# Splitting 13 kept weight blocks of a fused retention + MoE + MLP kernel during the first routing

## The edit

The 13 kept blocks are loaded and split during round 0's route. Per half block (26 in all): ScalarE copies the raw half to the high part; TensorE adds the identity times raw (float32) and minus the identity times high (fp32r) in one PSUM bank; ScalarE copies the sum to the low part. TensorE's products are placed between the steps of the route. Round 0 then streams only its other 11 blocks, whose low parts VectorE makes; GpSimd makes no low parts, and builds 5 of the 24 one-lane tables in place of 6. The raw buffers are now loaded from the end of the retention on. The 40 filler matmuls ahead of the first transposes become 20, behind a wait for the last kept half, with 10 more behind each group of transposes.

```diff
@@ -293,10 +298,8 @@
         expert = sbuf(ctx, "expert", [P, 2], I32)
         ones_f = sbuf(ctx, "ones_f", [P, NT])
 
-        WA_RING, WB_RING, A_RING, X_RING, SOFT_RING = 3, 5, 3, 3, 3
+        WA_RING, WB_RING, A_RING, SOFT_RING = 3, 5, 3, 3
         KEPT = 13
-        w_raw = sbuf(ctx, "w_raw", [P, X_RING, WCH])
-        kept = sbuf(ctx, "kept", [P, KEPT, 4, BANK], F32R)
         wa_hi = sbuf(ctx, "wa_hi", [P, WA_RING, BANK], F32R)
         wa_lo = sbuf(ctx, "wa_lo", [P, WA_RING, BANK], F32R)
         wb_hi = sbuf(ctx, "wb_hi", [P, WB_RING, BANK], F32R)
...
@@ -310,11 +313,15 @@
         a_lo = sbuf(ctx, "a_lo", [P, A_RING, CAP], F32R)
         soft = sbuf(ctx, "soft", [P, SOFT_RING, CAP])
 
+        kept = sbuf(ctx, "kept", [P, KEPT, 4, BANK], F32R)
+        w_raw = sbuf(ctx, "w_raw", [P, X_RING, WCH])
+
         S_BANK, STATE_BANK = 0, 5
         Y_BANKS = (4, 6, 7)
         ROUTE_BANK = 7
         ACC, WORK, N_WORK = 0, 4, 3
         SPAN = 65536.0
+        POOL_LANES = range(0, NT, 5)
         BIG = 1.7e38
         N_SUM = 4
         PER_SUM = NT // N_SUM
...
@@ -324,7 +331,7 @@
         per_ring = per_round - KEPT
 
         def streamed(s):
-            return s < total and (s < per_round or s % per_round < per_ring)
+            return s < total and s % per_round < per_ring
 
         plan = moe_plan(E, FE, FM, KD, LAG, AHEAD, X_RING, streamed)
...
@@ -417,8 +424,8 @@
 
 
 
-        stream_order = [s for s in range(total) if streamed(s)]
-        stream_at = {s: n for n, s in enumerate(stream_order)}
+
+        N_HALF = 2 * KEPT
 
         def ring_turn(s):
             r, i = divmod(s, per_round)
...
@@ -428,13 +435,23 @@
             r, i = divmod(turn, per_ring)
             return r * per_round + i
 
+        def load_turn(s):
+            return KEPT + ring_turn(s)
+
         def weights_split(w, s, layer):
-
-            n = stream_at[s if streamed(s) else s % per_round]
-            if n < per_round:
-                w.wait_ge(wb_split if layer else wa_split, n + 1)
+            i = s % per_round
+            if i >= per_ring:
+                w.wait_ge(kept_split, 2 * (per_round - 1 - i) + layer + 1)
             else:
-                w.wait_ge(wb_split_dve if layer else wa_split_dve, n - per_round + 1)
+                w.wait_ge(wb_split if layer else wa_split, ring_turn(s) + 1)
+
+        def kept_half(m):
+            step, layer = KEPT - 1 - m // 2, m % 2
+            return (w_raw[:, m // 2 % X_RING, layer * BANK:(layer + 1) * BANK],
+                    kept[:, step, 2 * layer, :], kept[:, step, 2 * layer + 1, :])
+
+        def kept_bank(m):
+            return WORK + m % N_WORK
 
         def weights(s, layer):
             i = s % per_round
...
@@ -445,7 +462,7 @@
             return wb_hi[:, ring_turn(s) % WB_RING, :], wb_lo[:, ring_turn(s) % WB_RING, :]
 
         def raw_half(s, layer):
-            return w_raw[:, stream_at[s] % X_RING, layer * BANK:(layer + 1) * BANK]
+            return w_raw[:, load_turn(s) % X_RING, layer * BANK:(layer + 1) * BANK]
 
         def io_free(w, r, j):
...
@@ -485,6 +502,9 @@
             load_qk(2)
             load_qtab(2)
             load_kv(2)
+            def load_raw(n, src):
+                e.dma_start(w_raw[:, n % X_RING, :], src).then_inc(ld_raw[n % X_RING], 16)
+
             for n in range(NT + 1):
                 if n >= 1:
                     m = n - 1
...
@@ -495,21 +515,27 @@
                     load_kv(n + RING - 1)
                     if n + RING - 1 < NCH:
                         load_qtab(n + RING - 1)
+                elif n < NT:
+                    load_raw(n - (NT - RING + 1), w_mlp[FM - 1 - (n - (NT - RING + 1))])
                 if n == 0:
                     e.dma_start(gate_cols[:].rearrange("p e d -> p (e d)"), gate_c.partition_broadcast(P)).then_inc(ld_gate, 16)
+            for n in range(RING - 1, KEPT):
+                w.wait_ge(kept_summed, 2 * (n - X_RING + 1))
+                load_raw(n, w_mlp[FM - 1 - n])
             reg = {}
-            for n, s in enumerate(stream_order):
+            for turn in range(E * per_ring):
+                s, n = ring_step(turn), load_turn(ring_step(turn))
                 r, i = divmod(s, per_round)
                 if i == 0:
                     w.wait_ge(expert_named, r + 1)
                     reg[r] = e.value_load(expert[0:1, r % 2:r % 2 + 1], min_val=0, max_val=E - 1)
                     e.nop().then_inc(expert_taken, 1)
-                if n < X_RING:
-                    w.wait_ge(logits_done, 1)
+                if turn < X_RING:
+                    w.wait_ge(kept_summed, 2 * (n - X_RING + 1))
                 else:
-                    weights_split(w, stream_order[n - X_RING], 1)
-                src = w_expert[reg[r], i] if i < FE else w_mlp[i - FE]
-                e.dma_start(w_raw[:, n % X_RING, :], src).then_inc(ld_raw[n % X_RING], 16)
+                    weights_split(w, ring_step(turn - X_RING), 0)
+                    weights_split(w, ring_step(turn - X_RING), 1)
+                load_raw(n, w_expert[reg[r], i] if i < FE else w_mlp[i - FE])
             for j in range(TJ):
                 w.wait_ge(st_out[j], 16 * E)
...
@@ -593,7 +619,19 @@
                 if n - 2 in GATE_ON_PE:
                     gate_turn(n - 2)
 
-            made = {"hits": 0, "tally": 0, "edges": 0, "slots": 0}
+            made = {"hits": 0, "tally": 0, "halves": 0}
+
+            def kept_lows(n):
+
+                for m in range(made["halves"], made["halves"] + n):
+                    raw, high, _ = kept_half(m)
+                    w.wait_ge(kept_high, m + 1)
+                    w.wait_ge(negated, 1)
+                    if m >= N_WORK:
+                        w.wait_ge(kept_split, m - N_WORK + 1)
+                    e.matmul(psum[:, kept_bank(m), :], ident, raw, start=True, stop=False)
+                    e.matmul(psum[:, kept_bank(m), :], minus[:], high, start=False, stop=True).then_inc(kept_summed, 1)
+                made["halves"] += n
 
             def search_sums(alone):
                 for i in range(8):
...
@@ -605,6 +643,7 @@
                                 mm = e.matmul(psum[:, ROUTE_BANK, j * E * PER_SUM:(j + 1) * E * PER_SUM], ones[:],
                                               hits[:, j, :, g * PER_SUM:(g + 1) * PER_SUM], start=g == 0, stop=g == N_SUM - 1)
                         mm.then_inc(hits_summed, 1)
+                        kept_lows(1)
                     yield
                     if not alone:
                         count_named(3 * E)
...
@@ -619,11 +658,14 @@
                 if r < E - 1:
                     if r == 0:
                         w.wait_ge(logits_done, 1)
+                        kept_lows(1)
                     yield
                     yield from search_sums(r == 0)
                     yield from search_sums(r == 0)
                     yield
                     count_named(E)
+                    if r == 0:
+                        kept_lows(2)
                     yield
                 else:
                     yield
...
@@ -633,15 +675,19 @@
                 e.matmul(psum[:, ROUTE_BANK, 32:34], before[:], edge_bf[:], start=True, stop=False, skip_group_check=True)
                 e.matmul(psum[:, ROUTE_BANK, 33:34], ones[:], edge_bf[:, 0:1], start=False, stop=True,
                          skip_group_check=True).then_inc(edges_summed, 1)
+                if r == 0:
+                    kept_lows(4)
                 yield
                 yield
                 yield
                 w.wait_ge(slots_made, 2 * (r + 1))
-                w.wait_ge(pool_lanes, NT // 4)
+                w.wait_ge(pool_lanes, len(POOL_LANES))
                 for t in range(NT):
                     mm = e.matmul(psum[:, ROUTE_BANK, 64:70], one_lane[:, t, :], slot_val[:, t].rearrange("p a v -> p (a v)"),
                                   start=t == 0, stop=t == NT - 1)
                 mm.then_inc(slots_summed, 1)
+                if r == 0:
+                    kept_lows(N_HALF - made["halves"])
                 yield
 
             def turn_tokens(r, ks):
...
@@ -655,6 +701,8 @@
                     mm = e.transpose(psum[:, b, j * P:(j + 1) * P], rows_io[:, j, k * P:(k + 1) * P], ident)
                     if j == TJ - 1:
                         mm.then_inc(tokens_turned, 1)
+                    if r == 0 and k == KD - 1:
+                        keep_busy(10, ROUTE_BANK - 1)
 
             def three(o, lh, ll, rh, rl, start, stop):
                 e.matmul(o, lh, rh, start=start, stop=False, skip_group_check=True)
...
@@ -713,7 +761,8 @@
             routing = {r: route(r) for r in range(1, E)}
             for _ in range(2):
                 next(routing[1])
-            keep_busy(40, ACC)
+            w.wait_ge(kept_split, N_HALF)
+            keep_busy(20, ROUTE_BANK - 1)
             turn_tokens(0, range(KD))
             for what, *of in plan:
                 if what == "route":
...
@@ -762,6 +811,20 @@
```

(75 more changed lines are left out.)

## What the kernel has to compute

```python
# retention: q, k, v of 4 x 8 x 768 x 64
for t in range(S):
    state = gamma[None, :, None, None] * state + np.einsum('bhd,bhe->bhde', k[:, :, t], v[:, :, t])
    y[:, :, t] = scale * np.einsum('bhd,bhde->bhe', q[:, :, t], state)
x = y.transpose(0, 2, 1, 3).reshape(3072, 512)
# MoE: N = 3072, D = 512, E = 8, F = 1024, cap = N // E = 384
logits = x @ w_gate
for idx in np.argsort(-logits.flatten()):      # greedy: best (token, expert) first
    tok, e = (int(idx) // E, int(idx) % E)
    if assigned[tok] >= 0 or counts[e] >= cap: continue
    assigned[tok] = e; counts[e] += 1
for e in range(E):
    out[assigned == e] = np.maximum(x[assigned == e] @ w1[e], 0.0) @ w2[e]
# dense MLP: d_ff = 2048
h = out @ w_in
return (np.maximum(h, 0.0) + np.log1p(np.exp(-np.abs(h)))) @ w_out
```

## Baseline

| what | value |
|---|---|
| median of 3 | 1057.59 us (1056.81 to 1059.22) |
| the profiled execution | 1060.45 us, span 1058.7 us |
| PE busy | 986.0 us (93%) |
| PEld busy | 897.6 us (85%) |
| DVE busy | 752.6 us (71%) |
| ACT busy | 502.1 us (47%) |
| POOL busy | 220.1 us (21%) |
| mean granted TensorE clock | 0.963 of full speed |

### Its profile

One profiled execution on the slowest core, in us unless ns is written; L12 is line 12 of the kernel. 1 busy time (PEld: TensorE's weight loads), 2 busy tenths in 40 slices (PEclk: granted clock), 3 DMA queues, 4 the chain that ended last, 5 costly groups with the idle time before them and its releaser, 6 DMA issues.

```text
span 1058.7 us, 16786 instructions
## 1 busy us (share of the span) xinstructions
PE 986.0 (93%) x6057; PEld 897.6 (85%) x6057; DVE 752.6 (71%) x2486; ACT 502.1 (47%) x1025; POOL 220.1 (21%) x195
## 2 busy tenths in 40 slices
PE   7999833898889999999999999999999999999997
PEld 7999723797779988998899889988998899989996
DVE  2899878779979768976896689768976744364321
ACT  1465600346653546354635463545354545464543
POOL 3799903645521001100110011001100110011001
PEclk9999955899989999999999999999999999999999
DMA  9888402433334003400340034003400351034000
GB/s 355 285 287 284 145 1 73 136 96 104 100 131 148 1 32 98 150 1 29 103 149 1 24 107 150 1 20 112 150 1 13 117 162 48 1 90 129 1 1 30
DMA packets 30275, 102.29 MB, mean 97 GB/s; under 512 B 3952, under 2 KB 4080, under 8 KB 30064
## 3 DMA queue, kind: packets, MB, share of 16 engines
q1 hardware_dynamic: 26352, 88.63, 25.4%
q0 software_dynamic: 3840, 12.59, 3.6%
HBM read 88.62 MB, written 12.58 MB: 96 GB/s over the span
## 4 chain that ended last, share of the span: by engine, by line
PE 71%; DVE 16%; POOL 7%; ACT 2%; issue 2%; DMA 1%; SPq 0%; POOLq 0%; DVEq 0%
PE psum L660 22%; PE psum L662 21%; PE psum L661 21%; POOL product L1203 4%; DVE hits L927 3%; DVE tally L931 2%; POOL kdec L1193 1%; POOL qdec L1189 1%; DVE wa_lo L1119 1%; PE psum L548 1%; PE psum L605 1%; DVE soft L1139 1%; DVE cand L954 1%; DVE wb_lo L1122 1%; DVE base L934 1%
## 5 line engine op out<-in xcount | busy, mean ns | idle before, releaser
L1139 DVE SCALAR_TENSOR_TENSOR soft<-psum,soft 128x384 f32<-128x384 f32 x128 | 71.1, 555 | 125.7 <-ACT soft L824 125.4
L660 PE MATMUL psum<-mT_hi,kept 128*128 128x384 f32 x416 | 147.2, 354 | 4.2 <-DVE soft L1139 4.2
L662 PE MATMUL psum<-mT_hi,kept 128*128 128x384 f32 x416 | 141.4, 340 | 0.0
L661 PE MATMUL psum<-mT_lo,kept 128*128 128x384 f32 x416 | 141.2, 339 | 0.0
L1226 POOL DMA_INDIRECT rows_io<-x_rows,tok x24 | 24.8, 1032 | 485.3 <-DVE tok L1105 480.3
L662 PE MATMUL psum<-kept,a_lo 128*128 128x512 f32 x312 | 123.8, 397 | 0.0
L661 PE MATMUL psum<-kept,a_hi 128*128 128x512 f32 x312 | 123.6, 396 | 0.0
L660 PE MATMUL psum<-kept,a_hi 128*128 128x512 f32 x312 | 121.9, 391 | 1.7 <-DVE a_lo L1131 1.7
L820 ACT ACTIVATE soft<-psum 128x384 f32<-128x384 f32 x128 | 62.8, 491 | 124.7 <-PE psum L662 124.0
L830 ACT CAST a_hi<-soft 128x384 fp32r<-128x384 f32 x128 | 65.7, 513 | 103.2 <-DVE soft L1139 103.0
L660 PE MATMUL psum<-xT_hi,wa_hi 128*128 128x384 f32 x256 | 89.9, 351 | 1.0 <-DVE xT_lo L1112 1.0
(11 more groups left out here) (158 smaller groups left out, 2307.3 us busy)
## 6 DMA issues: line engine op xcount, KB each, us to landing
w_raw<-w_expert SPq DMA_DIRECT2D x64, 512.0 KB, 3.6
chunk<-qkv SPq DMA_DIRECT2D x48, 512.0 KB, 5.9
w_raw<-w_mlp SPq DMA_DIRECT2D x37, 512.0 KB, 3.5
x_rows<-row SPq DMA_DIRECT2D x24, 256.0 KB, 2.7
gate_cols<-gate_c SPq DMA_DIRECT2D x1, 2048.0 KB, 16.8
qtab<-c_qtab SPq DMA_DIRECT2D x5, 256.0 KB, 8.9
mask<-c_mask SPq DMA_DIRECT2D x1, 512.0 KB, 5.5
rows_io<-x_rows,tok POOLq DMA_INDIRECT x24, 3.5
```

Of the source, the lines that this page charges most:

```text
L660: e.matmul(o, lh, rh, start=start, stop=False, skip_group_check=True)
L661: e.matmul(o, lh, rl, start=False, stop=False, skip_group_check=True)
L662: return e.matmul(o, ll, rh, start=False, stop=stop, skip_group_check=True)
L1139: e.scalar_tensor_tensor(out=q, in0=psum[:, work_bank(("step", s)), 0:CAP], scalar=0.0, in1=q, op0=ALU.max, op1=ALU.add).then_inc(soft_don ...
```

## Forecast, written ahead of the run

TensorE was taken to bound the rounds. Round 0's minus 19, plus 1 for the last halves and minus 1 for first products, with search steps' plus and minus 4, gave about minus 19: likeliest 1039 us, 8 in 10 between 1030 and 1050.

## On the chip

Run time went down by 1.5%.

The changed kernel takes 1042.52 us (median of 4, 1041.39 to 1044.58) against 1058.40 us (median of 4) of the kernel before: ratio 0.9846, 95% interval 0.9822 to 0.987. The profiled execution took 1042.53 us, span 1040.6 us, mean clock 0.991. PE busy rose to 1008.1 us (97%), POOL fell to 158.3 us (15%).

A forecast was written before the change was run, and what follows sets the result against it.

The forecast's parts named there:

- Round 0 becomes a later round, about 104 us, a gain of 19: Round 0, 123.5 us with idle gaps and slowed clock, loses 26 halves and GpSimd's splitting: about 104 us, a gain of 19.
- VectorE gains 22 splits and holds nothing up: In round 0 VectorE makes 22 more splits of 0.60 us, 13 us, as in every later round, delaying nothing.
- The pair just fits in the idle 1.27 us: In each route search step, one identity pair takes 1.3 us at full clock, up to 2.6 at half clock.
- Twelve search steps shorter by 0.3 us as their own sums run faster: In the route, once denser work raises the clock, 12 search steps each shorten by 0.3 us: minus 4 us.
- the dear steps at half clock: The route's first three or four search steps, before the clock rises, each grow by some 1.3 us: plus 4 us.
- The last three halves cost about 1 us beside the gather: At the route's end, the last three kept halves stand beside the gather and cost about 1 us.
- The prediction's minus 1: Round 0's first products run at full clock: minus 1 us.

## Afterwards

### Why the prediction was right, and which step of it was off

The main cause: in round 0's last 13 MLP steps (the kept steps, whose weights stay in SBUF) TensorE waited for VectorE, because GpSimd split the kept weights beside it. A GpSimd subtraction of 1.3 us held up some of VectorE's small instructions until it ended. VectorE was busy for 63.5 us in a stretch that TensorE can do in 58, and its results came late: TensorE waited 5.0 us for those of the next route and 4.8 for the softplus and low parts of the round's own steps, and what it did took 63.2 us at clock 0.93 in place of 57.9 at 1.00. The stretch took 72.4 us. With the splitting moved into the first route it takes 58.1, and that is 14.2 of the 18.4 us by which round 0 became shorter. Putting 26 subtractions back on GpSimd around these steps, with nothing reading them, made the stretch 68.2 us and the kernel 1051.45; 26 copies back on ScalarE in the same places left it at 58.2 and 1043.18.

**Round 0 becomes a later round, about 104 us, a gain of 19: held.** It went from 124.0 to 105.6 us, by 18.4. (Of the 48 low parts that the prediction puts there, 44 lay in this stretch and four ahead of it.) The reason given, that GpSimd's work slows VectorE and so starves TensorE, is what the added subtractions showed. The Trainium skill (SBUF — State Buffer, "Who interferes with whom") describes the pair of ports that GpSimd shares with VectorE as "an exclusive lock", taken by VectorE only for two SBUF inputs or in its two-port modes, and on this chip never by a `tensor_reduce`. By that rule the trace agrees for these forms: the threshold comparisons took 509 ns on average with GpSimd at work and 268 without, `cand` (the next thresholds, 3 columns with two SBUF inputs) 531 and 162, the reduction `tally` 752 and 753; and the softplus addition, with one input in PSUM, 550 and 557 (medians in the kept steps). The low part `a_lo` has two SBUF inputs as well and took 548 and 550 there; none of them began with more than 0.07 us of a subtraction left, so they show nothing either way.

**VectorE gains 22 splits and holds nothing up: held, with a limit.** One such split takes 0.68 us; the prediction's 0.60 is the piece of one that lay on the chain, so 22 are 15 us and not 13. They lie mostly in the expert steps (the round's first eight), where VectorE was busy for 33.8 of 38.9 us after. Given back to GpSimd, they left the kernel at 1044.62 us, which the intervals do not tell from 1042.52, and VectorE's busy time in the expert steps at 33.4 us. So which of the two engines makes these 22 decided little. The same held for the kept halves as long as they stayed in round 0: the kernel before with all 48 low parts on VectorE took 1055.47 us against 1058.91, with the kept steps at 69.8 us, VectorE busy for 58.4 of them and idle for 5.5 behind ScalarE's copies. Swapping a hold for a subtraction of 0.68 us keeps VectorE about as busy. Its busy time alone does not give the length of the stretch, as TensorE could do it in 58; what counts is which of its results come late. What paid was taking the splitting out of the steps in which VectorE also does the softplus, the low parts and the next route.

**The pair just fits in the idle 1.27 us: held.** An identity pair, the two products that make the low part of one kept half, was placed into the idle time of each step of the route's search. At full clock a pair takes 1.09 us from one to the next. The granted clock was 0.80 over the first 11.6 us of the route and 0.95 from 145 to 155 us; it came up during the first of the search steps, where three or four were forecast, and fell to 0.50 once more, from 153.9 to 157.3 us. With the pairs taken out, the clock was 0.50, the route 59.5 us in place of 57.8, and the kernel at 1044.50 us: the pairs are free, and the clock that they hold up gives at most about 2 us.

**Twelve search steps shorter by 0.3 us as their own sums run faster: missed.** A search step begins with twelve small sums of 48 columns. They took 0.66 us at granted clock 1.00 and 0.71 at 0.50, so a step went from 2.01 to 1.96 us. Over 16 steps that gives 0.8 us and not the forecast's 4. But the dear steps at half clock, which were to cost 4, cost about 1: only two of the 16 were long, 2.41 and 2.80 us, each with a pair of over 2 us. So the two errors nearly cancel, by luck: from the first step's sums to the last's it took 31.9 us before and 32.2 after.

**The last three halves cost about 1 us beside the gather: the place was right, the cause was not, and the cost was 2.** From the token list to round 0's first product it took 10.7 us in place of 8.7. The last kept half was done at 182.8 us, before the first gathered token rows came at 184.5; but the rows now landed 5.6 us behind their issue in place of 3.6, while the raw buffers refilled, with DMA at a share of 0.78 from the first issue to the last landing against 0.52. That the refills are what delayed the gather was read from the traces only; it was not tried.

The sum was 19 us; the medians moved by 15.9 (13.8 to 18.8 by the interval) and the two profiled spans by 18.1, of which 1.3 is retention's own scatter. What stays open is 4.2 of the kept steps' 14.2 us: loads, ScalarE's copies and GpSimd's work together took 72.4 us, GpSimd's alone 68.2, the copies alone 58.2; no run had the loads alone, or the copies with subtractions that wait for them. The remaining 4.2 us of round 0 lie before the kept steps (3.2 in the expert steps, 1.0 in the streamed MLP steps), part of them in first products that ran at half clock before and at full clock after. The prediction's minus 1 for those was not tried alone, and the expert steps took 40.4 us in one kernel that left them as they are, so 3.2 is not far above the scatter.

### What to carry to other kernels

Judge an offload to GpSimd by what VectorE's own instructions take while it runs, stage by stage: compare the mean of one form with GpSimd active and without, and see for which of VectorE's results TensorE waits. Where TensorE waits for VectorE, moving the work from one of the two engines to the other gives little (3.4 us here, for all 48 low parts); moving it in time, into a stretch where TensorE waits in 1.3 us gaps, gave 14.2 us in the kept steps for 1.5 in the route. Low parts by identity products cost nothing there: the route took 57.8 us with the products and 59.5 without.

### What the runs showed of the hardware

- A VectorE instruction of 3 columns with two SBUF inputs took up to 1.09 us while GpSimd subtracted, 0.16 otherwise; nothing in its size tells of it.
- A float32 product by the identity and an fp32r one, both of 512 columns, took 1.09 us together at clock 1.00; the trace books 1.02 and 0.80 us of overlapping busy time for them.
- 42 subtractions on GpSimd over the whole of round 0 that nothing read cost 23 us (1065.25 against 1042.52 us), about 0.54 us each; 26 of them around the kept steps alone cost 9 us, 0.34 each.
- Twelve bf16 products of 48 columns, each with a weight load, took 0.66 us at granted clock 1.00 and 0.71 at 0.50.
